# A fused attention, MoE and MLP kernel: the order of three small pieces of work at the start of its last stage

## What was changed

POOL waits until the third indirect load has landed before it starts the first loads of `w_out`. On DVE, the remainder of the last row block of `w_in` (`wi_lo[:, KD - 1]`) is made behind the first chunk's rows and remainders instead of ahead of them. PE no longer waits for that remainder ahead of the first chunk; it waits for the last high part and for the other remainders there, and for this remainder in front of the twelfth matmul of the first block, which is the first that reads it.

```diff
@@ POOL @@
             gather(0)
+            pool.wait_ge(first_gathered[CH - 1], 16)
             wo_v = w_out.rearrange("(t p) d -> t p d", p=P)
             for t in range(FI + CH):
@@ PE, hidden(c, f) @@
                 for z, (w, u, j) in enumerate(terms):
+                    if f == 0 and z == len(terms) - 1:
+                        pe.wait_ge(wi_split, KD)
                     last = pe.matmul(dst, w[:, j, P * f:P * f + P], u[:, j, :], ...)
@@ PE @@
             first_transposes()
-            pe.wait_ge(wi_split, KD)
+            pe.wait_ge(late_hi, KD - LATE)
+            pe.wait_ge(wi_split, KD - 1)
@@ DVE @@
             for t in range(LATE, KD - 1):
                 dve.tensor_copy(wi_hi[:, t, :], wi_raw[:, t - LATE, :]).then_inc(late_hi, 1)
-            for t in range(LATE, KD):
+            def late_rest(t):
                 dve.wait_ge(late_hi, t - LATE + 1)
                 dve.tensor_tensor(wi_lo[:, t, :], wi_raw[:, t - LATE, :], wi_hi[:, t, :].bitcast(F32), ALU.subtract
                                   ).then_inc(wi_split, 1)
+            for t in range(LATE, KD - 1):
+                late_rest(t)
...
             first_row(0)
             first_row(1)
             first_part(0)
             first_row(2)
             first_part(1)
             first_part(2)
+            late_rest(KD - 1)
             with dve.Fori(0, T_TILES // CH - 1) as c:
                 mlp_step(c, False)
```

## The computation

```python
def _moe2_ref(x, w_in, w_out, alpha):          # the last stage
    h = x @ w_in                               # 2304x512 @ 512x2048
    g = np.maximum(h, 0.0) + alpha * np.minimum(h, 0.0)
    return (g @ w_out).astype(np.float32)      # 2304x2048 @ 2048x512

def reference(**kwargs):
    attn_out = _attn_ref(q, k, v)              # block-causal, 4 batches, 8 heads, 576x64
    x = attn_out.transpose(0, 2, 1, 3).reshape(2304, 512)
    x = _moe_ref(x=x, ...)                     # top-1 of 8 experts, tokens skipped by a score
    return _moe2_ref(x=x, ...)
```

## Baseline

| | us |
|---|---|
| median of 3 runs (lowest to highest) | 849.06 (846.29 to 849.66) |
| the profiled execution | 845.68 |
| its span in the trace | 843.8 |
| PE busy | 801.0 (95% of the span) |
| DVE busy | 444.0 (53%) |
| POOL busy | 257.7 (31%) |

### Its profile

One profiled execution on the slowest core, in us unless ns is written; L12 is line 12 of the kernel. 1 busy time (PEld: TensorE's weight loads), 2 busy tenths in 40 slices (PEclk: granted clock), 3 DMA queues, 4 the chain that ended last, 5 costly groups with the idle time before them and its releaser, 6 DMA issues.

```text
span 843.8 us, 15165 instructions
## 1 busy us (share of the span) xinstructions
PE 801.0 (95%) x5137; PEld 701.3 (83%) x5138; DVE 444.0 (53%) x934; ACT 257.3 (30%) x621; POOL 257.7 (31%) x191
## 2 busy tenths in 40 slices
PE   6899999999489999999589999999999999999997
PEld 5687787786379999899479899989989999999996
DVE  4678778777846234244545643434443434444332
ACT  5465566565433322134211121121111112112111
POOL 7778777773011151113378610010000001000000
PEclk9999999999779999999879999999999999999999
DMA  7788888974839646167432120010002002001001
GB/s 159 194 218 224 233 224 213 238 217 120 266 114 322 238 162 223 40 237 278 161 122 84 38 75 0 0 41 34 0 0 75 0 0 75 0 0 38 1 1 38
DMA packets 94474, 99.16 MB, mean 118 GB/s; under 512 B 63984, under 2 KB 65136, under 8 KB 93936
## 3 DMA queue, kind: packets, MB, share of 16 engines
q1 hardware_dynamic: 85792, 70.89, 29.4%
q0 software_dynamic: 4208, 14.95, 5.9%
q10 hardware_dynamic: 4448, 13.01, 4.3%
HBM read 64.78 MB, written 20.19 MB: 101 GB/s over the span
## 4 chain that ended last, share of the span: by engine, by line
PE 91%; DVE 4%; DMA 2%; SPq 1%; issue 1%; ACT 0%; POOL 0%; DVEq 0%; POOLq 0%
PE bank L996 24%; PE bank L1007 23%; PE bank L946 11%; PE bank L960 9%; PE bank L816 5%; PE bank L804 5%; PE bank L827 4%; PE bank L851 2%; PE bank L797 2%; PE bank L770 2%; PE bank L833 1%; PE bank L984 1%; PE bank L933 1%; PE bank L806 1%; DMA u_sb<-y_slots,from_i 1%
## 5 line engine op out<-in xcount | busy, mean ns | idle before, releaser
L1528 DVE TENSOR_SCALAR g_sb<-bank,alpha_sb 128x384 f32<-128x384 f32 x96 | 59.3, 618 | 216.5 <-PE bank L996 216.4
L1187 ACT CAST g_hi<-g_sb 128x384 fp32r<-128x384 f32 x96 | 49.5, 515 | 321.8 <-DVE g_sb L1530 321.8
L996 PE MATMUL bank<-u_hi,wi_hi 128*128 128x384 f32 x384 | 130.5, 340 | 1.4 <-DVE u_lo L1501 1.4
L996 PE MATMUL bank<-u_hi,wi_lo 128*128 128x384 f32 x384 | 130.4, 339 | 0.0
L996 PE MATMUL bank<-u_lo,wi_hi 128*128 128x384 f32 x384 | 129.9, 338 | 0.0
L1007 PE MATMUL bank<-wo_lo,g_hi 128*128 128x512 f32 x285 | 112.6, 395 | 0.0
L1007 PE MATMUL bank<-wo_hi,g_hi 128*128 128x512 f32 x285 | 111.7, 392 | 0.8 <-DVE g_lo L1534 0.8
L1007 PE MATMUL bank<-wo_hi,g_lo 128*128 128x512 f32 x285 | 112.3, 394 | 0.0
L1075 ACT ACTIVATE p_sb<-bank,neg_max 128x128 f32<-128x128 f32 (+2 forms) x144 | 79.4, 552 | 66.9 <-DVE neg_max L1227 63.5
L946 PEld LDWEIGHTS bank<-rows_t,w_sb 128*128 128x128 f32 x832 | 96.7, 195 | 2.6 <-DVE rows_t L1445 1.5
L946 PE MATMUL bank<-rows_t,w_sb 128*128 128x128 f32 x832 | 96.9, 278 | 1.1 <-DVE rows_t L1445 1.1
(11 more groups left out here) (176 smaller groups left out, 1204.7 us busy)
## 6 DMA issues: line engine op xcount, KB each, us to landing
w_sb<-in_moe_w_dram ACTq DMA_DIRECT2D x6, 2048.0 KB, 8.3
w_sb<-in_moe_w_dram SPq DMA_DIRECT2D x6, 2048.0 KB, 10.2
qk_t<-qk_t SPq DMA_DIRECT2D x30, 288.0 KB, 3.4
w_sb<-in_moe_w_dram SPq DMA_DIRECT2D x16, 512.0 KB, 4.5
qk_t<-qk_t SPq DMA_DIRECT2D x34, 144.0 KB, 2.5
v_nat<-in_v_dram SPq DMA_DIRECT2D x32, 128.0 KB, 2.5
y_out<-in_moe_w_out_dram POOLq DMA_DIRECT2D x16, 256.0 KB, 2.9
out_dram<-y_out SPq DMA_DIRECT2D x16, 256.0 KB, 2.7
```

Of the source, the lines that this page charges most:

```text
L996: last = pe.matmul(dst, w[:, j, P * f:P * f + P], u[:, j, :], start=z == 0, stop=z == len(terms) - 1)
L1528: dve.tensor_scalar(g, a, 0.0, alpha_sb[:, f:f + 1], ALU.min, ALU.mult).then_inc(neg_done, 1)
```

## Timing with the edit

The edit hardly moved the run time (-0.34%).

| | before | after |
|---|---|---|
| median of 6 runs (lowest to highest), us | 846.88 (846.29 to 849.66) | 844.41 (842.69 to 845.88) |
| ratio, 95% interval | | 0.9966 (0.9953 to 0.9978) |
| profiled execution, its span, us | 845.68, 843.8 | 845.27, 843.4 |
| PE busy, us | 801.0 | 800.3 |
| DVE busy, us | 444.0 | 445.8 |

By the ratio the change makes the kernel 0.34% faster, 2.9 us of 846.9, with an interval of 1.9 to 4.0 us; the two medians differ by 2.5 us. The two spans differ by 0.4 us only. Over all the traces of this study that moment lies between 411.4 and 414.2 us. So the stretches here are measured from it.

The account below looks back on a forecast made before the run. PE's MLP start was taken to hang on the third indirect load, delayed by the w_out loads; without that delay PE starts 1.0 us sooner, and the DVE move adds nothing. The forecast was 848.1 us, range 845.8 to 850.2.

Parts of the forecast that it names:

- the move on DVE saves nothing of itself: DVE before the first tile: remainders end at 417.99, then DVE idles 1.71 us until the tile lands; gain nothing.
- w_out's loads delay the third tile by 1.1 us: Third indirect load on POOL: 4.0 us from issue end against the second's 2.9; the difference put down to w_out.
- the sum: Total forecast gain 1.0 us, a tenth of a per cent, from PE's earlier start; everything behind is PE's own work.
- The moved remainder doesn't reach PE: First MLP block: the 2.25 us piece ends about 2.25 us after PE's start; eleven matmuls take at least 2.7 us.
- The room between the end of the first w_out split and its first use: Split ends at 427.1, first use 436.38: 9 us, of which some 6 remain with rows about 3 us later.
- the strongest rival: Third load late by itself and later w_out rows out of room, PE waiting 2 to 3 us: 851.5 us.
- w_out running out of room: Rival's half: later w_out rows come too late while POOL also issues the second chunk's loads; PE waits 2 to 3 us.
- a third load late by itself: Rival's half: the third indirect load's lateness was its own, not through w_out; with the other half, 851.5 us.

## Review

### Why the prediction was wrong

**The outcome.** The kernel became 0.34% faster (844.41 us against 846.88, ratio 0.9966, interval 0.9953 to 0.9978), and in a repetition 0.44%. The forecast was 848.1 us, a gain of 1.0 us, with a range down to 845.8. The direction and "within 0.5%" were right; the size was too small by more than half. Of the 3.7 us between 848.1 and 844.41, 2.2 us are no fault of the mechanism: the forecast started from 849.06 us, the median of three runs, and the median of six is 846.88. The other 1.5 us are gain that it did not see. The main cause of the gain is that PE starts on the MLP 1.4 us sooner, from 16.1 to 14.7 us behind the last expert matmul (means of two traces each). Of that 0.93 us is the lengthened issue of an indirect load on POOL beside DVE's work, and 0.48 us is the third tile taken up sooner behind its issue.

**The step that failed: the move on DVE saves nothing of itself.** The forecast looked only at whether DVE was free when the first tile landed; it idled 1.71 us, so the move seemed worthless. It did not ask whom DVE's piece held up meanwhile. The row was there: POOL's issue of the second indirect load took 1.90 us while DVE made the remainders, and the third, behind them, 0.94. With the move alone the second issue took 0.95 us and the kernel was 0.18% faster (interval 0.05 to 0.31%). With both parts of the change kept and a subtraction of the same length, whose result nobody reads, put back in the old place, the issue took 1.90 us again, PE started 0.7 to 0.8 us later and the ratio was 0.9976 instead of 0.9956 to 0.9966.

**The step that was right in kind and too large in its term: w_out's loads delay the third tile by 1.1 us.** They do. With three loads right behind, the tile was taken up 4.33 us behind the end of its issue on average (4.02 to 4.81 in five traces), without them 3.60 us (3.38 to 3.87 in eight). That is 0.7 us on average, and 0.48 us between the two traces each of the two kernels. The landing itself, counted from the start of the issue, moved from 4.9 and 5.3 us to 4.4 and 4.6; in one of the two traces of the changed kernel DVE, busy with the tiles ahead, took the tile up 0.3 us after it had landed, so there the load was no longer the last thing waited for. With POOL's wait alone the kernel was 0.23% faster. The forecast took one landing (2.9 us for the second tile, behind its lengthened issue) as the measure for the third, which no run reached. Its 1.0 us comes near the 1.2 us by which PE started sooner in the first pair of traces, and that is luck: one term was too large and the other was left at nothing.

**What the sum left out.** It ended with PE's start; everything behind that was taken for PE's own work, of the same length. Two terms lie behind it. Second, at about 465 us DVE's row adds for the next chunk meet POOL's splits of w_out; the three adds took 5.4 us in the traces of before, with PE waiting 0.8 us, and 5.6 and 3.9 us in the two of the changed kernel, with a wait of 0.6 us in the first and none in the second. From the last expert matmul to the start of the second chunk the two kernels took 88.2 and 85.5 us in the mean, 2.7 us apart, which is the size of the measured gain: 1.4 from PE's start, 0.6 to 0.7 from the matmuls behind it, 0.6 from the second meeting (mean of two traces, in one of which it cost PE nothing).

**The points that held.** The moved remainder doesn't reach PE: even at 3.05 us it ended at 430.80, and the twelfth matmul, the first to read it, began at 431.57. Changing only where PE waits gave a ratio of 1.0002. The room between the end of the first w_out split and its first use was judged 9 us before and 6 after; it was 436.04 − 431.94 = 4.1 us after, since the moved remainder met POOL's first split (3.21 us instead of 1.29), which is enough. With the loads another 7.4 us later PE did wait 1.97 us for w_out and the kernel lost its whole gain (1.0014 of before, interval 1.0000 to 1.0028): that half of the strongest rival, w_out running out of room, was real in kind, only farther off. Its other half, a third load late by itself, was not what the runs showed.

**What stays open.** Why the clock comes back sooner in the changed kernel. In the traces in which POOL waits ahead of the w_out loads it came back 2.7 to 3.7 us behind PE's start, in those without that wait 5.0 to 5.3 us (PE not kept busy in either); but two traces with nearly the same spacing of PE's work ahead of the MLP (1.9, 1.8 and 2.5 us between the starts with the move alone, 1.9, 1.9 and 2.5 us with the unread subtraction put back) lie in different groups, 5.3 and 3.0 us. How often the second meeting costs PE its 0.8 us is open too: there is one trace for each kernel, two for these.

### What to carry to other kernels

An engine that is done in time may still cost time while it works. Before a piece is called free, look at whether an instruction of another engine beside it is longer than its twins; here the 0.95 us by which 1.90 us exceeds its twin was worth about as much (0.18%) as the wait that the change was about (0.23%). And a sum that ends where a stalled engine starts again is too short: the low clock behind the stall and the meetings farther on, whose phase moves with it, were nearly half of this gain.

### What the runs showed of the hardware

- A DVE subtraction of 128x2048 with both inputs in SBUF and POOL's issue of an indirect load exclude each other in part: an issue begun 1.1 us ahead of the piece's end took 1.90 us instead of 0.95 and ended 0.82 us behind the piece, in the kernel before and with an unread subtraction put back; one begun 0.1 us ahead of the piece's start took its usual 1.02 us, and so did one begun 0.2 us ahead of a piece's end (417.29 against 417.49). POOL's splits and DVE's pieces with two SBUF inputs lengthen each other too (3.21 and 3.05 us instead of 1.29 and 2.25; a row add of 0.75 us takes up to 2.0).
- Three direct loads of 256 KB issued right behind an indirect load went with a later taking up of its tile: 4.33 us behind the end of the issue against 3.60 (means of five and eight traces); one such load showed no delay (3.71, one trace).
- A pause of PE of 1.97 us was followed by matmuls at 0.63 us instead of 0.40 (granted clock 0.50). After pauses of 0.67, 1.08 and 0.56 us the four 128x128 transposes of a tile took 1.12 us instead of 0.66. With PE kept busy through the wait for the gathered tiles, the granted clock stayed at 1.00.
